# Five waits of the matmul engine: steps moved in three engines' programs, and a last tile that sums in another bank

## The chip, the core and the metric

The kernel runs on one core of a Trainium2 chip. Its engines work side by side: PE (TensorE: matrix products, results in PSUM), DVE (VectorE), ACT (ScalarE), POOL (GpSimd), and SP (SyncE), which here only issues DMAs. Each engine runs its own list of instructions in order, and semaphores are all that ties the lists together. The time is the device time of one execution in microseconds (us), as the median of three runs; less is better.

## What is computed

Attention with pooled keys, and then two MLPs, on 24,576 tokens of 128 channels in two batches:

```python
kv_pool = kv.reshape(B, H // r, r, W // r, r, C).mean(axis=(2, 4))
kv_flat = kv_pool.reshape(B, -1, C) @ w_sr          # 768 keys a batch; keys and values are the same
s = scale * (q @ k.transpose(0, 2, 1)); s = s - s.max(-1, keepdims=True)
a = np.exp(s); a /= a.sum(-1, keepdims=True) + 1e-09
x = a @ v
h = x @ w_in;  g = h * (1.0 / (1.0 + np.exp(-1.702 * h)));  y1 = g @ w_out      # 128 -> 2048 -> 128
h = np.maximum(y1 @ w_in2, 0.0);                            y  = (h * h) @ w_out2
```

Everything is float32. Each product is made of three passes of PE (`three_passes`, L315): each operand is split into a rounded part (`_hi`) and the rest (`_lo`), and hi*hi, lo*hi and hi*lo are summed in PSUM.

## The kernel before

The tokens go in 48 tiles of 512. Channels lie on the partitions, tokens in the free dimension. There are two MLPs, each with 16 blocks of 128 hidden units; two blocks are a *pair*, and 8 pairs (p = 0 to 7) a *half*. In a half PE makes the hidden values of a pair (`up`, into `h_bank[p % 2]`), ACT applies the gelu (first MLP) or relu and square (second MLP) into `act_full`, DVE splits them into `act_hi` (a CAST) and `act_lo` (a TENSOR_TENSOR), and three pairs later (`LAG`) PE adds them up (`down`), in `y1_bank` for the first MLP and in `yx_bank` for the second. These two are the halves of the PSUM tensor `sums`. `yx_bank` also takes the sum of the attention (`value`). `up` waits until ACT has read the bank's pair before (`h_read`), `down` until DVE has split its pair (`act_split`).

The order of every engine is written out by hand, in one function for each engine. The 46 middle tiles run in `iterations` (L213): `first_half(t)` carries the first MLP of tile t + 1, `second_half(t)` the second MLP of tile t and the scores of tile t + 3, and both carry the values of tile t + 2. Ahead of it stands a prologue, with the first tiles' attention, the first MLP of tile 0 (`first_pair(-1, p)`), the second MLP of tile 0 (`second_pair(0, p)`) and the first MLP of tile 1 (`first_pair(0, p)`). Behind it stands the last tile's second MLP.

A tile's attention takes these steps. PE: `score(a, j)` for each quarter j of tile a, into `s_bank`. DVE: `row_max`. ACT: `exp`, into `probs`. DVE: `turn(a, j)`, a transpose of each 32x32 block, and `invert(a)` after the last `exp`. SP: `move_turned(a)`, which waits for `invert(a)`, and then for all four `turn(a, j)`, and issues 16 DMAs that finish the transpose, into `pt_lo`; behind them it fetches the inverse sums, `inv_b`. ACT and DVE: `split_pt_hi`, `split_pt_lo`, in three pieces. PE: `value(a, c)`, six of them. DVE: `scale_x(a)`. ACT: `split_x_hi(a)`. POOL: `split_x_lo(a)`, behind which PE can start that tile's first MLP. POOL also splits the queries (`split_q_lo`) and, early on, the weights (`split_w`).

The keys of the second batch are made in the `first_half` of tile 21 (`project=True`), in six units, each a small product of PE into `s_bank` (`project_unit`), `kv_hi` on ACT and `kv_lo` on DVE. Here they stand behind pairs 1 to 6. `s_bank` is then wanted by the next score, ahead of which PE waits for the sixth `kv_lo` (L573).

In the last tile, `down` must not write `yx_bank` before ACT has copied the tile before out of it (`copy_y2`, behind the square of pair 2). The last pair is handled whole, as every other.

Of the kernel before, what the change touches and what calls it, by code (L numbers as in the profile page):

```python
# [17 lines left out]
TILES = BATCHES * N  # L18
# [34 lines left out]
def attention_mlp_mlp(nc: bass.Bass, q_t, kv_t, w_sr, w_all, eye, inv_row, y_t):  # L53
    ctx = ExitStack()
    with ctx:
# [6 lines left out]
        def sem(name):  # L62
            return ctx.enter_context(nc.semaphore(name))
# [122 lines left out]
        y1_hi_done = sem("y1_hi_done")  # L186
        y1_lo_done = sem("y1_lo_done")
        y2_copied = sem("y2_copied")

        block = ctx.enter_context(nc.Block())  # L190

# [122 lines left out]
        def _(pe):  # L314
# [75 lines left out]
            def source(m):  # L390
                return in_hi[m][:, :], in_lo[m][:, :]
# [40 lines left out]
            def second_half(t, src, free_sum, before=0, half=None):  # L432
                pe.wait_ge(y1_lo_done, t + 1)
                for p in range(PAIRS):
                    pair(1, before, p, second_pair(t, p), src, free_sum, half)
# [83 lines left out]
                pair(0, None, p, first_pair(-1, p), source(0), lambda: None, between_up, early_w(0))  # L519
            pe.wait_ge(w_lo_done, W_CHUNKS // 2)  # L520
            for p in range(PAIRS - LAG, PAIRS):
                if p == PAIRS - 1:
                    value(1, 0, 0)
                    value(1, 1, 0)
                for e in range(2):
                    down(0, 2 * p + e, first_pair(-1, p))
            for c in range(2, KC):
                value(1, c, 0)
            next_score(2, 2)

# [22 lines left out]
            def iteration(t, values, scores, load=False, chunk=False, project=False, last_scores=False):  # L553
                last = isinstance(t, int) and t == TILES - 2

                def between_first(p, e):
                    if project and 1 <= p <= 6 and e == 2:
                        if p == 1:
                            pe.wait_ge(exp_done, SUB * N)
                        project_unit(1, p - 1)  # L560
                    if values is not None and (p, e) == (PAIRS - 1, 2):
                        value(t + 2, 0, values)

                def between_second(p, e):
# [12 lines left out]

            iterations(pe, iteration)
            last = TILES - 1
            second_half(last, source(0), lambda: pe.wait_ge(y2_copied, last), before=1)  # L580
            for p in range(PAIRS - LAG, PAIRS):
                for e in range(2):
                    down(1, 2 * p + e, second_pair(last, p))

        @block.scalar
        def _(act):
# [82 lines left out]
                act.wait_ge(h_done, readers + 1)  # L669
                nc.scalar.activation(to, y1_bank, ACT.Copy).then_inc(y1_hi_done, 1)  # L670

            def copy_y2(t):
                act.wait_ge(act_used, second_pair(t, PAIRS))
                positive(act, y_stored, 16 * t)
                nc.scalar.activation(y_out, yx_bank, ACT.Copy).then_inc(y2_copied, 1)

            def first_half(t, values, scores, project=False):
                first = isinstance(t, int) and t == 1
                for p in range(PAIRS):
                    gelu(p, first_pair(t, p))  # L680
                    if project and 1 <= p <= 6:
                        kv_hi(1, p - 1)
                    if first and p == 1:
                        y1_hi(1, first_pair(0, PAIRS - 1), first_pair(0, PAIRS - 1), in_hi[1][:, :])
                    elif not first and p == 0:
                        y1_hi(t, first_pair(t - 1, PAIRS - 1), second_pair(t - 1, PAIRS - 1), in_hi[1][:, :])
                    elif not first and p == 2:
                        copy_y2(t - 1)
                    if values is not None and p == 5:
                        split_pt_hi(t + 2, 0)  # L690
                    if values is not None and p >= 6:
                        split_pt_hi(t + 2, 2 * (p - 5))
# [79 lines left out]
            for p in range(PAIRS):  # L772
                gelu(p, first_pair(0, p))
                if p == 2:
                    copy_y2(0)
                if p < 3:
                    split_pt_hi(2, 2 * p)
                if p == 3:
                    split_q_hi(4)
                if p == 6:  # L780
                    split_x_hi(2, second_pair(0, PAIRS), 0)

            def iteration(t, values, scores, load=False, chunk=False, project=False, last_scores=False):
# [2 lines left out]

            iterations(act, iteration)
            last = TILES - 1
            for p in range(PAIRS):
                rectify(p, second_pair(last, p), PAIRS * last + p)  # L790
                square(p, second_pair(last, p))
                if p == LAG - 1:
                    copy_y2(last - 1)
            copy_y2(last)

        @block.vector
        def _(dve):
# [90 lines left out]
            def first_half(t, values, scores, chunk=False, project=False):  # L888
                first = isinstance(t, int) and t == 1
                if values is not None:  # L890
                    invert(t + 2)
                for p in range(PAIRS):
                    if p == PAIRS - 1 and scores is not None:
                        row_max(t + 3, 0, score_view(s_bank))
                    split_gelu(t, p)
                    if project and 1 <= p <= 6:
                        kv_lo(1, p - 1)
# [62 lines left out]
            for p in range(PAIRS):  # L960
                if p == 2:
                    next_max(2, 0)
                if p == 6:
                    next_max(2, 1)
                split_gelu(-1, p)
                if p == 6:
                    split_pt_lo(1, 0)
            split_pt_lo(1, 2)
            split_pt_lo(1, 4)
            turn(2, 0)  # L970
# [4 lines left out]
            for p in range(PAIRS):  # L975
                if p == 1:
                    next_max(2, 3)
                if p == 2:
                    turn(2, 2)
                    turn(2, 3)  # L980
                if 4 <= p <= 6:
                    next_max(3, p - 3)
                split_square(0, p)
                if p == 2:
                    next_max(3, 0)
                    invert(2)
            for p in range(PAIRS):
                if p == 6:
                    scale_x(2)
                split_gelu(0, p)  # L990
                if p < 3:
                    split_pt_lo(2, 2 * p)
                if 3 <= p <= 6:
                    turn(3, p - 3)
# [3 lines left out]
                second_half(t, values, scores)  # L998

            iterations(dve, iteration)  # L1000
            for p in range(PAIRS):
                split_square(TILES - 1, p)

        @block.gpsimd
        def _(pool):
# [71 lines left out]
```

## Time and profile before

| | |
|---|---|
| time, median of 3 runs | 2544.69 us (2544.58 to 2544.72) |
| the profiled execution | 2544.58 us, of which the span of instructions is 2542.8 us |
| PE busy | 2521.2 us, 99% of the span |
| DVE busy | 2168.6 us, 85% |
| ACT busy | 1721.0 us, 68% |
| POOL busy | 172.3 us, 7% |
| PE waited for DVE `act_lo` | 3.0 us in 4 waits |
| PE waited for DVE `v_lo` (kv_lo of the second batch) | 1.6 us in 1 |
| PE waited for ACT `probs` (exp) | 1.4 us in 3 |
| PE waited for ACT `w_raw` (copy_y2 of the last tile but one) | 1.3 us in 1 |
| PE waited for POOL `in_lo` (split_x_lo of tile 2) | 1.1 us in 1 |

Times within the trace are counted from the first instruction. A row of the timeline has the start and the duration of one instruction, and in brackets how long its engine was idle before it and what ended that. A PE row's duration includes the way through the array: in an unbroken run products of 512 columns start every 0.23 us, while each is shown as 0.39 us long. [...]

### The profile page before, as it was taken

The page shows a single profiled execution, that of the slowest core. Times are in us where ns is not written, and L with a number is a line of the kernel's source. Part 1 is how long each engine was busy: PE and PEld are TensorE (multiplying, and loading weights), DVE is VectorE, ACT ScalarE, POOL GpSimd, SP SyncE. Part 2 cuts the span into 40 slices and gives each one's busy share as a digit, 9 for nine tenths or more (in the row PEclk, how much of TensorE's full clock was granted, in tenths as well). Part 3 has the DMA queues.
Part 4 walks back from the last instruction along what each step waited for, and adds up shares of the span by engine and source line. Part 5 has one row for each costly group of instructions (what it writes and reads, how often), then busy time and mean ns, then how long its engine had stood idle before and what let it go on. Part 6 is the DMA issues. An engine that isn't in the chain of part 4 may idle for free.

```text
span 2542.8 us, 34547 instructions
## 1 busy us (share of the span) xinstructions
PE 2521.2 (99%) x11352; PEld 2112.6 (83%) x11352; DVE 2168.6 (85%) x2285; ACT 1721.0 (68%) x1984; POOL 172.3 (7%) x132
## 2 busy tenths in 40 slices
PE   8999999999999999999999999999999999999999
PEld 7788888888888888888888888888888888888887
DVE  8888888888888888888888888888888888888876
ACT  5666667666766667666676667666676667666666
POOL 6100000000000000000000000000000000000000
PEclk9999999999999999999999999999999999999999
DMA  6122111221122111211112111221112111221110
GB/s 217 34 63 74 45 45 47 73 61 45 45 62 59 38 37 39 66 44 38 38 42 67 40 37 37 56 56 37 37 42 66 41 37 37 55 56 37 34 38 9
DMA packets 69830, 129.23 MB, mean 51 GB/s; under 512 B 21920, under 2 KB 22176, under 8 KB 69792
## 3 DMA queue, kind: packets, MB, share of 16 engines
q1 hardware_dynamic: 69504, 128.61, 18.8%
q8 instruction: 21, 0.34, 0.1%
q10 hardware_dynamic: 288, 0.13, 0.0%
q14 instruction: 17, 0.14, 0.0%
HBM read 42.07 MB, written 12.68 MB: 22 GB/s over the span
## 4 chain that ended last, share of the span: by engine, by line
PE 96%; DVE 2%; ACT 1%; issue 1%; DMA 0%; SPq 0%; POOL 0%; ACTq 0%; DVEq 0%
PE sums L316 16%; PE sums L318 16%; PE sums L317 16%; PE h_bank L316 13%; PE h_bank L318 13%; PE h_bank L317 13%; PE s_bank L316 3%; PE s_bank L317 3%; PE s_bank L318 3%; DVE act_hi L865 0%; DVE act_lo L858 0%; DVE pooled L802 0%; DMA act_full<-kv_t 0%; DVE pt_lo L839 0%; ACT act_full L653 0%
## 5 line engine op out<-in xcount | busy, mean ns | idle before, releaser
L858 DVE TENSOR_TENSOR act_lo<-act_full,act_hi 128x1024 fp32r<-128x1024 f32 x768 | 992.1, 1292 | 28.1 <-ACT act_hi L641 1.8
L865 DVE CAST act_hi<-act_full 128x1024 fp32r<-128x1024 f32 x764 | 573.3, 750 | 197.3 <-ACT act_full L664 116.8
L653 ACT ACTIVATE act_full<-h_bank 128x1024 f32<-128x1024 f32 x384 | 394.8, 1028 | 390.4 <-PE h_bank L318 385.7
L316 PE MATMUL sums<-act_hi,w_hi 128*128 128x512 f32 x1536 | 598.3, 390 | 4.4 <-DVE act_lo L858 3.0
L318 PE MATMUL sums<-act_lo,w_hi 128*128 128x512 f32 x1536 | 599.5, 390 | 0.0
L316 PE MATMUL h_bank<-in_hi,w_hi 128*128 128x512 f32 x1532 | 598.2, 390 | 1.1 <-POOL in_lo L1023 1.1
L317 PE MATMUL sums<-act_hi,w_lo 128*128 128x512 f32 x1536 | 597.6, 389 | 0.0
L318 PE MATMUL h_bank<-in_lo,w_hi 128*128 128x512 f32 x1532 | 596.3, 389 | 0.0
L317 PE MATMUL h_bank<-in_hi,w_lo 128*128 128x512 f32 x1532 | 596.1, 389 | 0.0
L659 ACT ACTIVATE relu<-h_bank 128x1024 f32<-128x1024 f32 x384 | 392.6, 1022 | 188.0 <-PE h_bank L318 187.8
L664 ACT ACTIVATE act_full<-relu 128x1024 f32<-128x1024 f32 x384 | 407.6, 1062 | 10.6
L316 PEld LDWEIGHTS sums<-act_hi,w_hi 128*128 128x128 f32 x1536 | 288.3, 188 | 66.5 <-DVE act_lo L858 4.9
L318 PEld LDWEIGHTS sums<-act_lo,w_hi 128*128 128x128 f32 x1536 | 288.3, 188 | 60.2
L317 PEld LDWEIGHTS sums<-act_hi,w_lo 128*128 128x128 f32 x1536 | 288.3, 188 | 59.9
L318 PEld LDWEIGHTS h_bank<-in_lo,w_hi 128*128 128x128 f32 x1532 | 287.6, 188 | 60.7
L316 PEld LDWEIGHTS h_bank<-in_hi,w_hi 128*128 128x128 f32 x1532 | 287.6, 188 | 56.4 <-POOL in_lo L1023 1.6
L317 PEld LDWEIGHTS h_bank<-in_hi,w_lo 128*128 128x128 f32 x1532 | 288.1, 188 | 54.7
L622 ACT ACTIVATE probs<-s_bank,neg_max 128x768 f32<-128x768 f32 x187 | 168.7, 902 | 155.0 <-DVE neg_max L818 154.1
L839 DVE TENSOR_TENSOR pt_lo<-pt_lo,pt_hi 128x1024 fp32r<-128x1024 f32 x141 | 172.4, 1223 | 77.7 <-ACT pt_hi L629 77.7
L1023 POOL TENSOR_TENSOR in_lo<-x_full,in_hi 128x512 fp32r<-128x512 f32 x48 | 66.9, 1394 | 1872.1 <-ACT in_hi L646 1872.1
L834 DVE STREAM_TRANSPOSE turned<-probs 128x768 f32<-128x768 f32 x188 | 182.4, 971 | 0.3 <-ACT probs L622 0.2
L818 DVE TENSOR_REDUCE neg_max<-s_bank 128x1 f32<-128x768 f32 x187 | 177.8, 951 | 4.4 <-PE s_bank L318 3.4
(125 smaller groups left out, 1848.8 us busy)
## 6 DMA issues: line engine op xcount, KB each, us to landing
pt_lo<-turned SPq DMA_DIRECT2D x752, 96.0 KB, 2.2
inv_b<-inv_row SPq DMA_DIRECT2D x48, 256.0 KB, 4.3
y_t<-w_raw SPq DMA_DIRECT2D x48, 256.0 KB, 4.1
q_raw<-q_t SPq DMA_DIRECT2D x46, 256.0 KB, 4.0
kv_late<-kv_t SPq DMA_DIRECT2D x13, 512.0 KB, 4.8
relu<-w_all SPq DMA_DIRECT2D x8, 256.0 KB, 4.5
probs<-kv_t SPq DMA_DIRECT2D x3, 512.0 KB, 9.1
turned<-kv_t SPq DMA_DIRECT2D x3, 512.0 KB, 11.4
```

The source lines that it names most:

```text
L316: nc.tensor.matmul(out, w_parts[0], m_parts[0], start=start, stop=False)
L317: nc.tensor.matmul(out, w_parts[1], m_parts[0], start=False, stop=False)
L318: return nc.tensor.matmul(out, w_parts[0], m_parts[1], start=False, stop=stop)
L622: nc.scalar.activation(probs[:, j, :].rearrange("p (h k) -> p h k", h=2), view, ACT.Exp, bias=neg_max[:, j:j + 1], accum_out=row_sum[:, j: ...
L653: nc.scalar.activation(act_full[:, p % 2, :], h_bank[p % 2][:, :], ACT.Gelu_apprx_sigmoid)\
L659: nc.scalar.activation(relu[:, p % 2, :], h_bank[p % 2][:, :], ACT.Relu).then_inc(h_read, 1)
L664: nc.scalar.activation(act_full[:, p % 2, :], relu[:, p % 2, :], ACT.Square)\
L818: nc.vector.tensor_reduce(neg_max[:, j:j + 1], view, axis=AX.XY, op=ALU.max, negate=True).then_inc(neg_max_done, 1)
L834: nc.vector.transpose(turned[:, :, :, j, :], probs[:, j, :].rearrange("p (c g u) -> p g c u", c=KC, g=GROUPS)).then_inc(turned_done, 1)
L839: nc.vector.tensor_tensor(pt_lo[:, :, c:c + 2, :], pt_lo[:, :, c:c + 2, :].bitcast(F32), pt_hi[:, :, c:c + 2, :].bitcast(F32), ALU.subtrac ...
L858: nc.vector.tensor_tensor(act_lo[p % 4][:, :], act_full[:, p % 2, :], act_hi[p % 4][:, :].bitcast(F32), ALU.subtract).then_inc(act_split, 1)
L865: nc.vector.tensor_copy(act_hi[p % 4][:, :], act_full[:, p % 2, :]).then_inc(act_hi_done, 1)
```

## The change

1. **Pair 7 of the first MLP of tile 0.** On DVE, the first piece of `split_pt_lo(1, 0)` goes behind the split of pair 7. On PE, `value(1, 0)` and `value(1, 1)` go behind the `down` of pair 7.
2. **Transposes.** In the second MLP of tile 0, DVE's `turn(2, 2)` goes ahead of pair 1's split, `invert(2)` ahead of pair 2's, and `turn(2, 3)` behind pair 4's.
3. **x.** In the first MLP of tile 1, `scale_x(2)` on DVE and `split_x_hi(2)` on ACT go one pair ahead.
4. **Second batch's projection.** The six units stand behind pairs 0 to 5 rather than 1 to 6, on PE, ACT and DVE.
5. **Last tile.** Its second MLP sums in `y1_bank`, so no wait for `copy_y2` of the tile before is left. The last pair's relu, square, cast and subtraction run in halves of 512 columns, each with semaphores of its own, and PE's last two `down` wait for one half each.

`copy_y2` also waits for its store first and for the sum second, in place of the other way round.

```diff
@@ prologue, PE
             for p in range(PAIRS - LAG, PAIRS):
-                if p == PAIRS - 1:
-                    value(1, 0, 0)
-                    value(1, 1, 0)
                 for e in range(2):
                     down(0, 2 * p + e, first_pair(-1, p))
-            for c in range(2, KC):
+            for c in range(KC):
                 value(1, c, 0)
             next_score(2, 2)
@@ iteration, PE (ACT's kv_hi and DVE's kv_lo likewise)
-                    if project and 1 <= p <= 6 and e == 2:
-                        if p == 1:
+                    if project and p < KV_UNITS and e == 2:
+                        if p == 0:
                             pe.wait_ge(exp_done, SUB * N)
-                        project_unit(1, p - 1)
+                        project_unit(1, p)
@@ last tile, PE
-            second_half(last, source(0), lambda: pe.wait_ge(y2_copied, last), before=1)
-            for p in range(PAIRS - LAG, PAIRS):
-                for e in range(2):
-                    down(1, 2 * p + e, second_pair(last, p))
+            def last_down(f):
...
+                return three_passes(y1_bank, (w_hi[:, w], w_lo[:, w]),
+                                    (act_hi[f // 2 % 4][:, half], act_lo[f // 2 % 4][:, half]),
+                                    f == 0, f == FC - 1)
+            pe.wait_ge(y1_lo_done, last + 1)
+            for f in range(FC):
+                n = second_pair(last, f // 2)
+                if f % 2 == 0:
+                    pe.wait_ge(h_read, n - 1)
+                up_end = last_up(f, n)
+                if f == FC - 2:
+                    up_end.then_inc(last_block_done, 1)
+                elif f % 2 == 1:
+                    up_end.then_inc(h_done, 1)
+                if f < 2 * LAG:
+                    down(1, f - 2 * LAG + FC, n - LAG)
+                    continue
...
+            for f in range(FC - 2 * LAG, FC):
+                if f < FC - 2:
...
+                else:
+                    pe.wait_ge(last_split, f - FC + 3)
+                down_end = last_down(f)
@@ last tile, ACT
-            for p in range(PAIRS):
+            for p in range(PAIRS - 1):
...
+            for e in range(2):
+                half = slice(512 * e, 512 * e + 512)
+                if e == 0:
+                    act.wait_ge(last_block_done, 1)
+                else:
+                    act.wait_ge(h_done, n + 1)
+                nc.scalar.activation(relu[:, p % 2, half], h_bank[p % 2][:, half], ACT.Relu).then_inc(last_relu_done, 1)
+                act.wait_ge(last_relu_done, e + 1)
+                nc.scalar.activation(act_full[:, p % 2, half], relu[:, p % 2, half], ACT.Square)\
+                    .then_inc(last_square_done, 1)
+            copy_y2(last, y1_bank)
@@ prologue, ACT
-                if p == 6:
+                if p == 5:
                     split_x_hi(2, second_pair(0, PAIRS), 0)
@@ prologue, DVE
                 split_gelu(-1, p)
-                if p == 6:
-                    split_pt_lo(1, 0)
+            split_pt_lo(1, 0)
             split_pt_lo(1, 2)
@@
             for p in range(PAIRS):
                 if p == 1:
                     next_max(2, 3)
+                    turn(2, 2)
                 if p == 2:
-                    turn(2, 2)
-                    turn(2, 3)
+                    invert(2)
                 if 4 <= p <= 6:
                     next_max(3, p - 3)
                 split_square(0, p)
                 if p == 2:
                     next_max(3, 0)
-                    invert(2)
+                if p == 4:
+                    turn(2, 3)
             for p in range(PAIRS):
-                if p == 6:
+                if p == 5:
                     scale_x(2)
                 split_gelu(0, p)
@@ last tile, DVE: pair 7's CAST and TENSOR_TENSOR on 512 columns each, twice
```

DVE's order at the end of the first MLP of tile 0, before. `act_lo2` is the split of pair 6, `act_hi3` and `act_lo3` that of pair 7, `pt_lo` a piece of `split_pt_lo(1, c)`:

```order
L818 TENSOR_REDUCE neg_max<-s_bank 128x1
L858 TENSOR_TENSOR act_lo2<-act_full,act_hi2 128x1024
L839 TENSOR_TENSOR pt_lo<-pt_lo,pt_hi 128x4x256
L865 CAST act_hi3<-act_full 128x1024
L858 TENSOR_TENSOR act_lo3<-act_full,act_hi3 128x1024
L839 TENSOR_TENSOR pt_lo<-pt_lo,pt_hi 128x4x256 x2
```

And now:

```order
L871 TENSOR_REDUCE neg_max<-s_bank 128x1
L911 TENSOR_TENSOR act_lo2<-act_full,act_hi2 128x1024
L918 CAST act_hi3<-act_full 128x1024
L911 TENSOR_TENSOR act_lo3<-act_full,act_hi3 128x1024
L892 TENSOR_TENSOR pt_lo<-pt_lo,pt_hi 128x4x256 x3
```

One subtraction of `pt_lo` has gone from ahead of pair 7's split to behind it.

DVE's order in the second MLP of tile 0, from pair 0's `act_lo0` to pair 4's `act_lo0`, before (`turned` is a `turn`, `guarded` and `inv_sum` are `invert(2)`, `neg_max` is a `row_max`):

```order
L858 TENSOR_TENSOR act_lo0<-act_full,act_hi0 128x1024
L818 TENSOR_REDUCE neg_max<-s_bank 128x1
L865 CAST act_hi1<-act_full 128x1024
L858 TENSOR_TENSOR act_lo1<-act_full,act_hi1 128x1024
L834 STREAM_TRANSPOSE turned<-probs 128x24x32 x2
L865 CAST act_hi2<-act_full 128x1024
L858 TENSOR_TENSOR act_lo2<-act_full,act_hi2 128x1024
L818 TENSOR_REDUCE neg_max<-s_bank 128x1
L823 TENSOR_SCALAR guarded<-row_sum 128x4
L826 RECIPROCAL inv_sum<-guarded 128x4
L865 CAST act_hi3<-act_full 128x1024
L858 TENSOR_TENSOR act_lo3<-act_full,act_hi3 128x1024
```

And now, from the same instruction on:

```order
L911 TENSOR_TENSOR act_lo0<-act_full,act_hi0 128x1024
L871 TENSOR_REDUCE neg_max<-s_bank 128x1
L887 STREAM_TRANSPOSE turned<-probs 128x24x32
L918 CAST act_hi1<-act_full 128x1024
L911 TENSOR_TENSOR act_lo1<-act_full,act_hi1 128x1024
L876 TENSOR_SCALAR guarded<-row_sum 128x4
L879 RECIPROCAL inv_sum<-guarded 128x4
L918 CAST act_hi2<-act_full 128x1024
L911 TENSOR_TENSOR act_lo2<-act_full,act_hi2 128x1024
L871 TENSOR_REDUCE neg_max<-s_bank 128x1
L918 CAST act_hi3<-act_full 128x1024
L911 TENSOR_TENSOR act_lo3<-act_full,act_hi3 128x1024
```

The first transpose has moved ahead of pair 1's split, the second is out of this piece: it stands behind pair 4's split, two row maxima and two pairs further on.

## Rows read from the trace of the kernel before

**Rows 1.** Who PE waited for (total us, times, longest us), one row of eleven.

```profile
PE sums L316 <- DVE act_lo L858: 3.0, 4, 1.2
```

**Rows 2.** Timeline of PE at pair 7 (start us, us, instruction, idle before).

```profile
65.66 0.40 PE L318 MATMUL sums<-pt_lo,v_hi 128*128 128x512 f32 x1
67.28 0.50 PE L316 MATMUL sums<-act_hi,w_hi 128*128 128x512 f32 x1 [1.23 <-DVE act_lo L858]
67.62 0.40 PE L317 MATMUL sums<-act_hi,w_lo 128*128 128x512 f32 x1
```

**Rows 3.** Timelines of DVE and of POOL in the same stretch.

```profile
61.28 1.45 DVE L858 TENSOR_TENSOR act_lo<-act_full,act_hi 128x1024 fp32r<-128x1024 f32 x1
...
64.20 1.77 DVE L865 CAST act_hi<-act_full 128x1024 fp32r<-128x1024 f32 x1
66.00 1.22 DVE L858 TENSOR_TENSOR act_lo<-act_full,act_hi 128x1024 fp32r<-128x1024 f32 x1
...
61.59 1.60 POOL L1016 CAST w_hi<-relu 128x512 fp32r<-128x512 f32 x1
63.27 2.15 POOL L1018 TENSOR_TENSOR w_lo<-relu,w_hi 128x512 fp32r<-128x512 f32 x1
```

**Rows 4.** Timelines of DVE, POOL, ACT and PE in tile 0's second MLP.

```profile
78.66 0.96 DVE L818 TENSOR_REDUCE neg_max<-s_bank 128x1 f32<-128x768 f32 x1 [0.29 <-PE s_bank L318]
...
80.26 2.20 DVE L858 TENSOR_TENSOR act_lo<-act_full,act_hi 128x1024 fp32r<-128x1024 f32 x1
...
79.87 1.50 POOL L1010 TENSOR_TENSOR q_lo<-q_raw,q_hi 128x512 fp32r<-128x512 f32 x1 [5.00 <-ACT q_hi L603]
...
85.25 1.03 ACT L659 ACTIVATE relu<-h_bank 128x1024 f32<-128x1024 f32 x1 [0.71 <-PE h_bank L318]
87.06 0.90 ACT L622 ACTIVATE probs<-s_bank,neg_max 128x768 f32<-128x768 f32 x1 [0.78 <-DVE guarded L823]
...
88.11 0.44 PE L316 MATMUL s_bank<-k_hi,q_hi 128*128 128x384 f32 x1 [0.84 <-ACT probs L622]
```

**Rows 5.** Timelines of DVE and POOL where a transpose runs beside POOL.

```profile
40.15 0.97 DVE L834 STREAM_TRANSPOSE turned<-probs 128x768 f32<-128x768 f32 x1
...
40.03 1.29 POOL L1023 TENSOR_TENSOR in_lo<-x_full,in_hi 128x512 fp32r<-128x512 f32 x1 [0.95 <-ACT in_hi L646]
```

**Rows 6.** SP's issue of `move_turned(2)`, landing of its DMAs, and their readers.

```profile
87.64 10.36 SPq L235 DMA_DIRECT2D pt_lo<-turned  x16
...
DMA to landing us min/median/max: 2.1/2.2/2.2
...
103.26 1.05 ACT L629 ACTIVATE pt_hi<-pt_lo 128x1024 fp32r<-128x1024 f32 x1
...
106.83 0.39 PE L316 MATMUL h_bank<-in_hi,w_hi 128*128 128x512 f32 x1
```

**Rows 7.** Timelines of DVE, POOL and PE at tile 2's x.

```profile
121.99 1.02 DVE L853 TENSOR_TENSOR x_full<-sums,inv_b 128x512 f32<-128x512 f32 x1
...
123.75 2.25 POOL L1023 TENSOR_TENSOR in_lo<-x_full,in_hi 128x512 fp32r<-128x512 f32 x1 [10.12 <-ACT in_hi L646]
...
126.05 0.50 PE L316 MATMUL h_bank<-in_hi,w_hi 128*128 128x512 f32 x1 [1.14 <-POOL in_lo L1023]
```

**Rows 8.** Timeline of PE behind the projection.

```profile
1193.63 0.44 PE L316 MATMUL s_bank<-k_hi,q_hi 128*128 128x384 f32 x1 [1.55 <-DVE v_lo L811]
```

**Rows 9.** Timelines of PE, ACT and DVE in the last tile.

```profile
2521.34 0.50 PE L316 MATMUL sums<-act_hi,w_hi 128*128 128x512 f32 x1 [1.33 <-ACT w_raw L675]
...
2538.08 0.50 PE L316 MATMUL sums<-act_hi,w_hi 128*128 128x512 f32 x1 [0.80 <-DVE act_lo L858]
...
2520.71 0.58 ACT L675 ACTIVATE w_raw<-sums 128x512 f32<-128x512 f32 x1
...
2533.91 1.03 ACT L659 ACTIVATE relu<-h_bank 128x1024 f32<-128x1024 f32 x1 [0.59 <-PE h_bank L318]
...
2534.08 1.22 DVE L858 TENSOR_TENSOR act_lo<-act_full,act_hi 128x1024 fp32r<-128x1024 f32 x1
```

More of the change, by code:

```diff
@@ L188, in attention_mlp_mlp @@
         y2_copied = sem("y2_copied")
+        last_block_done = sem("last_block_done")
+        last_relu_done = sem("last_relu_done")
+        last_square_done = sem("last_square_done")
+        last_hi_done = sem("last_hi_done")
+        last_split = sem("last_split")
         block = ctx.enter_context(nc.Block())
@@ L579, in _, with last_up @@
             last = TILES - 1
-            second_half(last, source(0), lambda: pe.wait_ge(y2_copied, last), before=1)
-            for p in range(PAIRS - LAG, PAIRS):
-                for e in range(2):
-                    down(1, 2 * p + e, second_pair(last, p))
+            def last_up(f, n):
+                w = slice(2 * FF + 128 * f, 2 * FF + 128 * f + 128)
+                half = slice(f % 2 * 512, f % 2 * 512 + 512)
+                return three_passes(h_bank[f // 2 % 2][:, half], (w_hi[:, w], w_lo[:, w]), source(0), True, True)
+            def last_down(f):
+                w = slice(3 * FF + 128 * f, 3 * FF + 128 * f + 128)
+                half = slice(f % 2 * 512, f % 2 * 512 + 512)
+                return three_passes(y1_bank, (w_hi[:, w], w_lo[:, w]),
[14 more added lines that the diff above has]
+                    continue
+                if f % 2 == 0:
+                    pe.wait_ge(act_split, n - LAG + 1)
+                down_end = last_down(f - 2 * LAG)
+                if f % 2 == 1:
+                    down_end.then_inc(act_used, 1)
+            for f in range(FC - 2 * LAG, FC):
+                if f < FC - 2:
+                    if f % 2 == 0:
+                        pe.wait_ge(act_split, second_pair(last, f // 2) + 1)
+                else:
+                    pe.wait_ge(last_split, f - FC + 3)
+                down_end = last_down(f)
+                if f % 2 == 1:
+                    down_end.then_inc(act_used, 1)
         @block.scalar
@@ L670, in y1_hi, with copy_y2 @@
                 nc.scalar.activation(to, y1_bank, ACT.Copy).then_inc(y1_hi_done, 1)
-            def copy_y2(t):
+            def copy_y2(t, bank=yx_bank):
+                positive(act, y_stored, 16 * t)
                 act.wait_ge(act_used, second_pair(t, PAIRS))
-                positive(act, y_stored, 16 * t)
-                nc.scalar.activation(y_out, yx_bank, ACT.Copy).then_inc(y2_copied, 1)
+                nc.scalar.activation(y_out, bank, ACT.Copy).then_inc(y2_copied, 1)
             def first_half(t, values, scores, project=False):
@@ L680, in first_half @@
                     gelu(p, first_pair(t, p))
-                    if project and 1 <= p <= 6:
-                        kv_hi(1, p - 1)
+                    if project and p < KV_UNITS:
+                        kv_hi(1, p)
                     if first and p == 1:
@@ L793, in _ @@
                     copy_y2(last - 1)
-            copy_y2(last)
+            p, n = PAIRS - 1, second_pair(last, PAIRS - 1)
+            act.wait_ge(square_done, PAIRS * TILES - 2)
+            act.wait_ge(act_split, n - 1)
+            for e in range(2):
[9 more added lines that the diff above has]
+            copy_y2(last, y1_bank)
         @block.vector
@@ L895, in first_half @@
                     split_gelu(t, p)
-                    if project and 1 <= p <= 6:
-                        kv_lo(1, p - 1)
+                    if project and p < KV_UNITS:
+                        kv_lo(1, p)
                     if first and p == 1:
@@ L1000, in _ @@
             iterations(dve, iteration)
-            for p in range(PAIRS):
+            for p in range(PAIRS - 1):
                 split_square(TILES - 1, p)
+            p, n = PAIRS - 1, second_pair(TILES - 1, PAIRS - 1)
+            dve.wait_ge(act_used, n - 3)
+            for e in range(2):
+                half = slice(512 * e, 512 * e + 512)
+                dve.wait_ge(last_square_done, e + 1)
+                nc.vector.tensor_copy(act_hi[p % 4][:, half], act_full[:, p % 2, half]).then_inc(last_hi_done, 1)
+                dve.wait_ge(last_hi_done, e + 1)
+                nc.vector.tensor_tensor(act_lo[p % 4][:, half], act_full[:, p % 2, half],
+                                        act_hi[p % 4][:, half].bitcast(F32), ALU.subtract).then_inc(last_split, 1)
         @block.gpsimd
```

## The prediction

> **What bounds the kernel now.** I read the shares of busy time first: PE is busy for 99% of the span, so only what PE waits for, or the work it is given, can move the time. PE's instructions are the same in number and shape before and after, so its work stays. Next I read the list of who waited for whom; [rows 1] is its row with the most waits, and the reader is to see that PE's waits are few and short. Then I read PE's timeline at each. A wait costs a little more than the idle time that the row shows. In [rows 2] the last product starts at 65.66, the next one would start 0.23 us later, at 65.89, and starts at 67.28: 1.39 us are lost, not the 1.23 of the bracket, since a product's shown duration runs on while the next one could already start. The product behind it follows 0.34 rather than 0.23 us later, which is 0.11 more. So each wait costs its idle time, 0.16 for this overlap (1.39 - 1.23), and 0.11 for the restart: idle plus 0.27. To see what a moved step does, I read DVE, ACT, POOL and SP beside PE at that place, and count an offset from before: how much later (+) or earlier (-) PE stands in the changed kernel.
>
> **1. Pair 7.** Before, PE ran two value steps (six products, 1.4 us) and then waited until DVE's `act_lo` ended at 67.23 [rows 2, 3]. Now the two steps come behind, so PE starts to wait 1.4 us earlier and has to do them afterwards. This gains only if pair 7's split ends more than 1.4 us earlier. What is taken from in front of it filled DVE from the end of pair 6's `act_lo`, 61.28 + 1.45 = 62.73, to the cast at 64.20, 1.5 us [rows 3], but POOL stands in the way. In [rows 3] the two engines take turns: POOL's cast starts at 61.59, but needs 1.60 us and ends at 63.19, 0.46 behind the end of DVE's `act_lo` (62.73). DVE's cast starts at 64.20, takes 1.77 us, and ends 0.55 behind the end of POOL's subtraction (65.42). An instruction issued while the other engine holds the turn ends a nearly full duration behind the other's end. With these steps the new order gives: POOL's cast ends at 63.19; DVE's cast, issued at 62.7, ends at 63.74; POOL's subtraction ends about 1.15 behind that (65.42 is 1.2 behind the start of DVE's cast, 64.20), at 64.89; DVE's `act_lo`, issued at 63.78, ends 1.09 behind that, as 82.46 is behind 81.37 in [rows 4]: at 65.98. PE goes on at 66.03, 1.25 us earlier than before, and has 1.4 us more to do. Offset **+0.14**: this edit gains nothing. Were POOL out of the way, `act_lo` would end at 64.6 and PE gain 1.2; the other end is a full wait more for POOL, +0.5.
>
> [...] By a rule of shared bandwidth both engines would run at about half speed, the split would end near 66.9, and the edit would lose 1.1 us.
>
> **2. Transposes.** Before, PE waited three times for `exp` in this half, once for the split of pair 1. The order now puts a transpose (0.97 us) ahead of pair 1's cast. A transpose does not take turns with POOL: in [rows 5] both have their undisturbed 0.97 and 1.29 us though they overlap. So POOL's `split_q_lo(3)`, which before began at 79.87, behind DVE's cast, and was held up [rows 4], now runs through from 80.01 to 81.30, and the cast, issued at 80.6, ends 0.55 behind it, at 81.85. `act_lo` then takes 1.22 and ends at 83.11. Before it ended at 82.46 [rows 4]. PE's `down` goes on 0.65 later: offset **+0.65**. The next wait is that for `exp(3, 0)`. Before, it waited for `guarded`, that is for `invert(2)`, behind the row maximum [rows 4]. `invert` is now early, and the maximum ends at 86.1. What comes late next is ACT's relu of pair 4, ahead of it in ACT's order. It waits for PE's `up` of pair 4, starts at 85.25 + 0.66 = 85.91, ends at 86.94, and `exp` follows in 0.9 (they overlap by 0.1; its accumulator row ends it) and ends at 87.83. PE's score starts at 87.88 and not at 88.11 [rows 4]. Offset **-0.23**. The scores behind it go by the same chain (relu, exp, score) as before and keep it. Bounds: -1.1 if nothing of that wait were left, 0 if `exp` were as late as before.
>
> **The price of a step that only seems to be out of the way.** `turn(2, 3)` now ends late. SP issues the 16 DMAs of `move_turned(2)` only behind all four transposes. Before, it waited for `invert(2)` last and started at 87.64 [rows 6]. Now `turn(2, 3)` stands behind the maximum of score (3, 1) and the split of pair 4: that maximum starts 1.4 behind the score's start (six products of 0.17 and the way out), and maximum, cast, `act_lo` and transpose take 0.9 + 0.7 + 1.2 + 0.9, so it ends at 87.88 + 5.1 = 93.0. SP starts there, 5.4 us later than before. The last DMA is issued 9.8 behind the first and lands 2.2 us later [rows 6], at 105.0. Its first reader is ACT's `pt_hi`, which ran at 103.26 [rows 6] and would now run at 103.0. It is held for 2 us, and the gelu of pair 1 is behind it in ACT's order: `pt_hi` and gelu take 1.97 together, so the gelu ends at 107.0. PE's `up` of pair 3 needs that bank and would start at 106.83 - 0.23 = 106.60 [rows 6]. It starts at 107.04: 0.44 and 0.1 for the restart, offset **+0.31**. Later pairs have room. The end above: 1.6 more if the DMAs need 13.6 us as a batch can; below: none.
>
> **3. x.** Before, `scale_x` ended at 123.01, POOL's subtraction at 126.00, and PE lost 1.14 + 0.27 = 1.41 [rows 7]. PE would have gone on at 126.05 - 1.30 = 124.75, with the offset 125.06. Now `scale_x` follows the transpose of pair 4, a pair earlier, and behind the last value step, which PE ends near 119.8; so it ends near 120.9, ACT's copy at 121.5, and POOL, held by DVE's `act_lo` as before, is done near 123.9, 1.2 us in time. The whole 1.41 goes: offset **-1.10**. A full POOL instruction's delay (1.3) would leave 0.1 of it.
>
> **4. Projection.** 1.55 us idle and 0.27 make 1.82 [rows 8]. The sixth `kv_lo` was one pair too late for the score. A pair on PE is 12 products of 0.23, 2.7 us, so it now comes 2.7 to 3 us earlier, 1 us ahead of the score. What PE wants next, `value` and the next `exp`, has room of 1 us or more. The units cost PE the same. Offset **-2.92**. Bounds: 1.0 to 1.82.
>
> **5. Last tile.** The wait for `w_raw` [rows 9] is 1.33 + 0.27 = 1.60. In its place `down` waits for pair 0's split alone, as every other `down` does without a pause. Offset **-4.52**. The last wait, for pair 7's `act_lo`, is 0.80 + 0.27 = 1.07 [rows 9]. In halves: an ACT instruction of 512 columns takes 0.58, against 1.03 for 1024, and ACT is free at 2533.91 - 0.59 = 2533.3 of the old time [rows 9]. So relu, square, relu, square end at 2534.55 for the first half and 2535.8 for the second. DVE is free at 2535.30 [rows 9]; cast and subtraction of a half take an estimated 0.4 and 0.65 (half of 0.69 and 1.22 and a little), so the halves are ready at 2536.4 and 2537.4, and PE wants them at 2538.08 - 0.96 = 2537.12 and, three products on, at 2537.81. Both are in time by 0.4 or more, and the whole 1.07 goes: **-5.59**. If half instructions cost as much as whole ones, DVE would end at 2539.15 and PE's last block start at 2539.2, 0.3 later than now (2538.88 by [rows 9] and three products), rather than 1.07 earlier.
>
> The sum is made against the profiled execution, 2544.58 us (span 2542.8 and 1.8 around it), 0.11 below the median shown: 2544.58 - 5.59 = **2539.0 us**.
>
> **Rivals.** (A) Everything asked for is got: no POOL in the way at 1 and 2, DMAs in time. It adds 0.5 to 1.5: **2537.9**. For it: POOL's rows are rough; against: the turns in [rows 3] are regular. (B) The DMAs or halves disappoint: landing 1.6 us later, or the last pair not gaining: **2540.4**. (C) The gain of x or of the projection goes to the next wait in line: **2540.6**, since each holds 1.4 to 1.8. For it: DVE is 85% busy; against: DVE idles before `pt_lo` in that stretch. (D) Slower: `move_turned(2)`. Behind its slack each us of delay costs PE a us. From 5.6 us more than forecast, that is a landing behind 110.5, the kernel is slower than before. It needs DMAs that are issued every 1.0 us rather than 0.65 [rows 6]; at 1.3 each it is 9.8 us more, **2548.8**. Against: SP does nothing else then. A pause of PE could also cost clock, but the one at pair 7 (1.6 us idle) is no longer than that of [rows 8], behind which products run at the same pace.
>
> **How the numbers follow.** Forecast 0.56, A 0.18, B 0.13, C 0.10, D 0.03. A gain of over 0.2% (about what can be told from no change here) means below 2539.60. The forecast's own range, 2538.3 to 2539.8, lies below that for nine tenths; A is below, B, C and D are above. Faster 0.50 + 0.18 = 0.68 and a little of B, 0.70; slower 0.02; the rest, 0.28, within 0.2%. The range takes in A, B and most of C: 2537.5 to 2540.7.
>
> **What would show it.** Right: no PE wait for `v_lo`, `in_lo` or `w_raw`; one for `act_lo` at pair 7 of about 1.6 us idle; one for `act_lo` near 83 that is longer than before; ACT idle for 2 us before the first `pt_hi` of tile 2 and a short wait of PE for `h_bank` behind it, at 107; the last two `down` without pause. Wrong: pair 7's split ending at 65 or earlier, the 16 DMAs landing before 103, or a wait in the iterations that was not there.

## The result, and the profile after

The changed kernel takes **2539.91 us** (median of 19 runs, 2539.83 to 2540.29), the kernel before 2544.69 us in the runs beside them (2544.52 to 2544.89). The ratio is 0.9981, with a 95% interval of 0.9975 to 0.9987: 4.8 us faster. The forecast was 2539.0 us, 0.9 too low, and its range, 2537.5 to 2540.7, holds the time. The gain of 0.19% lies just short of the 0.2% that the prediction took as a bound (2539.60 us): it gave 0.70 to more than that, and 0.28 to what came. The time is also 0.1 above what the prediction calls the forecast's own range, 2538.3 to 2539.8. The profiled execution took 2539.88 us, with a span of 2538.1 us. PE is busy for 2520.1 us of it, 99%, and its granted clock is at full level in all 40 slices, as before (mean 1.000 in both).

The list of who PE waited for in the changed kernel (total us, times, longest us):

```profile
PE sums L322 <- DVE act_lo L911: 3.1, 3, 1.6
PE h_bank L515 <- ACT in_hi L686: 0.9, 1, 0.9
PE sums L322 <- ACT w_raw L715: 0.7, 1, 0.7
...
PE s_bank L322 <- ACT probs L662: 0.5, 2, 0.3
...
PE h_bank L322 <- ACT act_full L693: 0.2, 1, 0.2
```

The waits for `v_lo` and for `in_lo` are gone. `act_lo` has one wait less than in [rows 1], yet about the same total (3.1 for 3.0), and its longest is now 1.6. `w_raw` is still there, but as a reading of the timeline shows, it is another wait: the one in the last tile is gone, and one at 109 us has come. PE's timeline at the places that changed:

```profile
66.04 0.50 PE L322 MATMUL sums<-act_hi,w_hi 128*128 128x512 f32 x1 [1.60 <-DVE act_lo L911]
...
83.18 0.50 PE L322 MATMUL sums<-act_hi,w_hi 128*128 128x512 f32 x1 [0.98 <-DVE act_lo L911]
...
87.88 0.44 PE L322 MATMUL s_bank<-k_hi,q_hi 128*128 128x384 f32 x1
...
106.96 0.50 PE L322 MATMUL h_bank<-in_hi,w_hi 128*128 128x512 f32 x1 [0.23 <-ACT act_full L693]
...
109.31 0.50 PE L322 MATMUL sums<-pt_hi,v_hi 128*128 128x512 f32 x1 [0.69 <-ACT w_raw L715]
109.65 0.40 PE L323 MATMUL sums<-pt_hi,v_lo 128*128 128x512 f32 x1
...
1191.72 0.33 PE L322 MATMUL s_bank<-k_hi,q_hi 128*128 128x384 f32 x1
...
2534.15 0.39 PE L322 MATMUL sums<-act_hi,w_hi 128*128 128x512 f32 x1
...
2534.60 0.39 PE L324 MATMUL sums<-act_lo,w_hi 128*128 128x512 f32 x1
```

Both kernels give PE the same 11,352 matmuls, so the start of the n-th one can be set against the n-th of before. That gives an offset for every place, which the prediction's offsets can be read against (where parts 1 and 4 change the order of the products, it is taken behind the moved piece):

| place | forecast | measured |
|---|---|---|
| behind pair 7's wait | +0.14 | +0.16 |
| behind pair 1's split (83 us) | +0.65 | +0.67 |
| score (3, 1) (88 us) | -0.23 | -0.23 |
| behind the late DMAs (107 us) | +0.31 | +0.24 |
| first product of `value(2, 0)` and restart (109 us) | +0.31 | **+1.23** |
| tile 2's first MLP (126 us) | -1.10 | -0.17 |
| behind the projection | -2.92 | -2.02 |
| last tile, behind pair 0's `down` | -4.52 | -3.62 |
| last products | -5.59 | -4.72 |

One step is wrong, at 109 us, by 0.99. All others come within 0.1 of their forecast.

ACT's timeline of the changed kernel there:

```profile
102.09 1.03 ACT L693 ACTIVATE act_full<-h_bank 128x1024 f32<-128x1024 f32 x1
104.94 1.06 ACT L669 ACTIVATE pt_hi<-pt_lo 128x1024 fp32r<-128x1024 f32 x1 [1.82 <-DMA pt_lo<-turned]
105.90 1.01 ACT L693 ACTIVATE act_full<-h_bank 128x1024 f32<-128x1024 f32 x1
106.81 1.05 ACT L669 ACTIVATE pt_hi<-pt_lo 128x1024 fp32r<-128x1024 f32 x1
107.75 1.01 ACT L693 ACTIVATE act_full<-h_bank 128x1024 f32<-128x1024 f32 x1
108.66 0.60 ACT L715 ACTIVATE w_raw<-sums 128x512 f32<-128x512 f32 x1
```

The first `pt_hi` of tile 2 waits for the DMAs, as forecast: 1.82 us. Behind it ACT runs without a gap through gelu, `pt_hi`, gelu, and `copy_y2(0)` (L715), which ends at 109.26. `value(2, 0)` begins a new sum in `yx_bank`, and so waits until `copy_y2(0)` has read the one before. In the kernel before, that copy ended at 107.92, and PE began `value(2, 0)` at 108.19:

```profile
107.33 0.59 ACT L675 ACTIVATE w_raw<-sums 128x512 f32<-128x512 f32 x1
...
108.19 0.39 PE L316 MATMUL sums<-pt_hi,v_hi 128*128 128x512 f32 x1
```

It had 0.27 us of slack, or 0.22 without the 0.05 that the hand-over takes (109.26 to 109.31), and stood four instructions of ACT behind the one that the DMAs hold up. The copy now ends 1.34 later, and PE itself comes 0.24 later: 1.34 - 0.24 - 0.22 is 0.88, and with the 0.11 for the restart it is the 0.99 that the table shows.

DVE's, POOL's and SP's timelines of the changed kernel:

```profile
62.70 1.07 DVE L918 CAST act_hi<-act_full 128x1024 fp32r<-128x1024 f32 x1
63.80 2.19 DVE L911 TENSOR_TENSOR act_lo<-act_full,act_hi 128x1024 fp32r<-128x1024 f32 x1
...
79.69 0.97 DVE L887 STREAM_TRANSPOSE turned<-probs 128x768 f32<-128x768 f32 x1
80.58 1.28 DVE L918 CAST act_hi<-act_full 128x1024 fp32r<-128x1024 f32 x1
81.90 1.23 DVE L911 TENSOR_TENSOR act_lo<-act_full,act_hi 128x1024 fp32r<-128x1024 f32 x1
...
91.96 0.97 DVE L887 STREAM_TRANSPOSE turned<-probs 128x768 f32<-128x768 f32 x1
...
2532.64 0.42 DVE L1061 CAST act_hi<-act_full 128x512 fp32r<-128x512 f32 x1
2533.09 0.69 DVE L1063 TENSOR_TENSOR act_lo<-act_full,act_hi 128x512 fp32r<-128x512 f32 x1
```

```profile
61.61 1.61 POOL L1078 CAST w_hi<-relu 128x512 fp32r<-128x512 f32 x1
63.30 1.61 POOL L1080 TENSOR_TENSOR w_lo<-relu,w_hi 128x512 fp32r<-128x512 f32 x1
...
80.02 1.30 POOL L1072 TENSOR_TENSOR q_lo<-q_raw,q_hi 128x512 fp32r<-128x512 f32 x1 [5.00 <-ACT q_hi L643]
```

```profile
92.96 10.35 SPq L241 DMA_DIRECT2D pt_lo<-turned  x16
...
DMA to landing us min/median/max: 2.1/2.2/2.2
```

At pair 7 the cast takes 1.07 and the subtraction 2.19 us, against 1.77 and 1.22 in [rows 3]: the split begins 1.5 us earlier and ends 1.23 us earlier. At pair 1, `turn(2, 2)` and POOL's `q_lo` overlap at 0.97 and 1.30 us, as in [rows 5] to 0.01, and the cast, which starts within `q_lo`, takes 1.28 us and ends 0.54 behind it. The second transpose ends at 92.93, and SP starts there, 5.3 us later than in [rows 6].

### The profile page after: what moved, and what is told of

Same layout as the page of the kernel before. It is cut to its first block, busy times and chain, and to the rows that moved or that the text cites. A ratio compares the mean times of both kernels' runs of the same rounds, so it can differ in the third digit from the quotient of the medians.

```text
span 2538.1 us, 34549 instructions
## 1 busy us (share of the span) xinstructions
PE 2520.1 (99%) x11352; PEld 2112.6 (83%) x11352; DVE 2168.3 (85%) x2287; ACT 1720.6 (68%) x1986; POOL 170.7 (7%) x132
## 4 chain that ended last, share of the span: by engine, by line
PE 97%; DVE 1%; ACT 0%; SPq 0%; DMA 0%; issue 0%; ACTq 0%
PE sums L322 16%; PE sums L324 16%; PE sums L323 16%; PE h_bank L322 14%; PE h_bank L324 13%; PE h_bank L323 13%; PE s_bank L322 3%; PE s_bank L323 3%; PE s_bank L324 3%; DVE act_lo L911 0%; SPq L241 0%; DVE pooled L855 0%; DMA act_full<-kv_t 0%; DVE act_hi L918 0%; DVE neg_max L871 0%
```

## The experiments

Each is the changed kernel with one edit (the last with two), or the kernel before with one part of the change. Each was timed beside the kernel before, at 2544.66 to 2544.74 us there. In the short diffs, - is the changed kernel (in experiment 7 the kernel before).

**1. The copy ahead of the second gelu.** `e1_copy_first`, on ACT:

```diff
             for p in range(PAIRS):
                 gelu(p, first_pair(0, p))
-                if p == 2:
+                if p == 1:
                     copy_y2(0)
```

> The changed kernel with one step moved: ACT's copy_y2(0) stands behind the gelu of pair 1, ahead of the second pt_hi, and no longer behind the gelu of pair 2. Theory: the pause of PE at 109.3 in the changed kernel (0.69 us idle, 0.85 by starts, and 0.1) was the wait of value(2, 0) for that copy, pushed back by the late DMAs. Then it is gone and the time falls by 0.96 to 2538.95, and the pause for h_bank at 107 stays. Rival: value is held by pt_lo, and the copy was only the last of two; then a pause of 0.3 or more stays and the time is 2539.5 or above.

Measured: 2538.97 us (2538.81 to 2539.23), 0.94 less than the changed kernel. Its ACT and PE rows:

```profile
104.87 1.06 ACT L669 ACTIVATE pt_hi<-pt_lo 128x1024 fp32r<-128x1024 f32 x1 [1.83 <-DMA pt_lo<-turned]
105.84 1.01 ACT L693 ACTIVATE act_full<-h_bank 128x1024 f32<-128x1024 f32 x1
106.74 0.59 ACT L715 ACTIVATE w_raw<-sums 128x512 f32<-128x512 f32 x1
...
108.40 0.39 PE L322 MATMUL sums<-pt_hi,v_hi 128*128 128x512 f32 x1
108.63 0.40 PE L323 MATMUL sums<-pt_hi,v_lo 128*128 128x512 f32 x1
```

The DMAs are as late as before, ACT still waits 1.83 us for them, and PE runs through `value(2, 0)` without a pause. So the copy's place in ACT's order is what the step missed, and it is worth the 0.9 us.

**2. The transpose a pair earlier.** `e2_turn_pair3`, on DVE:

```diff
-                if p == 4:
+                if p == 3:
                     turn(2, 3)
```

> The changed kernel with DVE's turn(2, 3) behind the split of pair 3 rather than pair 4. Theory: the two pauses of PE at 107 (0.48) and 109.3 (0.96) both come from the 16 DMAs, which SP may not issue before that transpose. SP starts at 89.0, the last one lands at 101, before ACT asks at 103.0; both pauses go, and the time is 2539.91 - 1.44 = 2538.47. Rival: the transpose now in front of the maximum of score (3, 1) pushes the chain of exp and score back, and gives 0.5 or more of it away: 2539.0 or above.

Measured: 2538.44 us (2538.31 to 2538.72), 1.47 less. SP's and ACT's rows:

```profile
89.00 10.35 SPq L241 DMA_DIRECT2D pt_lo<-turned  x16
...
103.05 1.05 ACT L669 ACTIVATE pt_hi<-pt_lo 128x1024 fp32r<-128x1024 f32 x1
...
107.11 0.59 ACT L715 ACTIVATE w_raw<-sums 128x512 f32<-128x512 f32 x1
```

SP starts 4 us earlier, and `pt_hi` has no idle time before it. Both waits of PE, at 107 and 109, are gone, with nothing in their place: the transpose does fit behind pair 3's split.

**3. Pair 7 put back.** `e3_pair7_back` undoes part 1 on PE and DVE:

```diff
             for p in range(PAIRS - LAG, PAIRS):
+                if p == PAIRS - 1:
+                    value(1, 0, 0)
+                    value(1, 1, 0)
...
-            for c in range(KC):
+            for c in range(2, KC):
@@ DVE
-            split_pt_lo(1, 0)
+                if p == 6:
+                    split_pt_lo(1, 0)
```

> The changed kernel with part 1 (pair 7) undone on PE and DVE. Theory: that part cost 0.14 us, as PE's longer wait and the two value steps behind it outweigh the split that comes earlier; undone, PE's wait for act_lo is again 1.23 us idle at 67.3, score (2, 2) starts 0.14 earlier, and the time is 2539.8. Rival: the part gained what it was for, 1 us; then 2540.9.

Measured: 2539.82 us (2539.68 to 2540.61). That is 0.09 less than the changed kernel, too little to tell from nothing in the times. In its trace PE stands 0.11 us earlier from pair 7 on, as the offset of +0.16 has it: part 1 brings nothing.

**4. POOL out of the way.** `e4_pool_late` lets POOL begin the last weights' chunk only behind `split_pt_lo(1, 4)`, the third and last piece of that split:

```diff
@@ POOL, the loop over the weights
+                if n == W_CHUNKS - 1:
+                    pool.wait_ge(pt_lo_done, 3)
```

> The changed kernel with one wait added on POOL: the last chunk of weights is split only when all three pieces of split_pt_lo(1, c) are done, so POOL is idle beside the split of pair 7. Theory: VectorE's cast and subtraction of pair 7 took 1.07 and 2.19 us instead of 0.69 and 1.22 because POOL's instructions alternate with them. Without POOL they end at 64.65 and PE goes on at 64.7 rather than 66.04: the time falls by 1.34, to 2538.57. Rival: DVE was held by something else in that stretch (ACT, DMA); then the durations and the time stay, 2539.9. A second rival: the weights, now ready near 70, hold ACT's first relu (it starts at 74.4): then 2539 or more.

Measured: 2538.58 us (2538.51 to 2539.04), 1.33 less. DVE, POOL and PE:

```profile
62.72 0.69 DVE L918 CAST act_hi<-act_full 128x1024 fp32r<-128x1024 f32 x1
63.45 1.23 DVE L911 TENSOR_TENSOR act_lo<-act_full,act_hi 128x1024 fp32r<-128x1024 f32 x1
...
68.40 0.61 POOL L1078 CAST w_hi<-relu 128x512 fp32r<-128x512 f32 x1 [6.72 <-DVE pt_lo L892]
69.09 1.30 POOL L1080 TENSOR_TENSOR w_lo<-relu,w_hi 128x512 fp32r<-128x512 f32 x1
...
64.73 0.50 PE L322 MATMUL sums<-act_hi,w_hi 128*128 128x512 f32 x1 [0.27 <-DVE act_lo L911]
```

Alone, the cast takes 0.69 us, not 1.07, and the subtraction 1.23, not 2.19: the split ends at 64.68 rather than 65.99, and all of it comes back as time (1.31 in the offset of PE). So POOL's chunk is what kept the split from ending sooner. It is not shown that part 1 would gain without POOL, since no run holds POOL back with DVE's and PE's order of before. By an estimate from the rows it would not. Before, the first piece of `pt_lo` stood in front of the cast, also beside POOL and longer for it (1.62 us, and 1.22 in experiment 4):

```profile
62.65 1.62 DVE L839 TENSOR_TENSOR pt_lo<-pt_lo,pt_hi 128x1024 fp32r<-128x1024 f32 x1
```

At DVE's durations without POOL (1.22, 0.69 and 1.23) the old order would end pair 7's split near 65.8, by an estimate from these rows. PE's value steps last until 65.89 [rows 2], so PE would hardly wait: nearly the whole 1.50 (1.23 and 0.27) would come back, against the 1.15 by which PE in this run is ahead of the kernel before at that place.

**5. The transposes put back.** `e5_turns_back` undoes part 2:

```diff
@@ DVE, the second MLP of tile 0
                 if p == 1:
                     next_max(2, 3)
-                    turn(2, 2)
                 if p == 2:
-                    invert(2)
+                    turn(2, 2)
+                    turn(2, 3)
...
                 if p == 2:
                     next_max(3, 0)
-                if p == 4:
-                    turn(2, 3)
+                    invert(2)
```

> The changed kernel with part 2 (transposes and invert in tile 0's second MLP) undone on DVE, all else as changed. Theory: part 2 gained 0.37 us up to score (3, 1) and lost 0.48 and 0.96 to the late DMAs behind it, a net loss of 1.09; undone, PE waits again for exp(3, 0), 0.84 us idle near 88.2, and the pauses at 107 and 109 are gone: 2538.8. Rival: the gain of 1.1 us of x depends on the earlier transposes; then it is lost again and the time is 2540 or more.

Measured: 2538.76 us (2538.68 to 2538.99), 1.15 less. So part 2 as a whole is a loss. The offsets of the changed kernel split it: +0.51 at pair 1's split, -0.90 at `exp(3, 0)`, +0.47 at the DMAs, +0.99 at the copy, together +1.07.

**6. The last pair whole.** `e10_whole_last_pair` keeps the last tile's sum in `y1_bank` but handles pair 7 as every other: the halves' instructions on ACT and DVE are replaced by whole ones, and PE's last two `down` wait for `act_split`.

> The changed kernel with the last tile's last pair whole again (relu, square, cast, subtraction of 1024 columns, PE waits once for both), the other bank kept. Theory: the halves gained 1.07, all of the wait for act_lo at the end: 2540.98, and PE idle 0.80 before the last six products. Rival: half instructions cost nearly what whole ones do and gained less than 0.5: 2540.4 or less.

Measured: 2541.04 us (2540.87 to 2541.44), 1.13 more. PE's row:

```profile
2534.31 0.50 PE L322 MATMUL sums<-act_hi,w_hi 128*128 128x512 f32 x1 [0.80 <-DVE act_lo L893]
```

The wait of [rows 9] is back with its 0.80 us, and costs 1.13 with overlap and restart (1.07 by the reckoning; PE stands 0.98 later in the two traces).

**7. Three parts alone, in the kernel before.** `e7_last_tile_only` has part 5 alone, together with the changed order of the two waits in `copy_y2`, `e8_x_only` part 3 and `e9_projection_only` part 4. The last two:

```diff
@@ e8, ACT and DVE likewise
-                if p == 6:
+                if p == 5:
                     scale_x(2)
@@ e9, PE (ACT and DVE likewise)
-                    if project and 1 <= p <= 6 and e == 2:
-                        if p == 1:
+                    if project and p < KV_UNITS and e == 2:
+                        if p == 0:
...
-                        project_unit(1, p - 1)
+                        project_unit(1, p)
```

> The kernel before with part 5 alone (last tile in the other bank, last pair in halves, copy_y2 with its waits in the other order). Theory: the parts add up, since each takes a pause of PE out of a run that is otherwise bound by PE: 1.60 + 1.07 less than before, 2542.0. Rival: parts 3 and 4 are what gives the last tile its slack, so it gains less by itself: 2542.6 or more.

> The kernel before, with part 3 alone: scale_x(2) and split_x_hi(2) one pair ahead in the first MLP of tile 1; all else as before. Theory (each edit's gain is its own, idle time and restart): PE's wait for POOL's in_lo, 1.14 + 0.27 = 1.41 us, goes, and nothing behind it takes its place: 2544.7 - 1.4 = 2543.3 us. Rival (the next step in line eats it, or it needed the earlier edits): PE waits for ACT's in_hi or for the next split in its place, and the time stays at or above 2544.2 us.

> The kernel before, with part 4 alone: the six units of the second batch's projection behind pairs 0 to 5, all else as before. Theory: PE's wait for the sixth v_lo, 1.55 + 0.27 = 1.82 us, goes, and no other wait in tile 21 takes its place: 2544.7 - 1.8 = 2542.9 us. Rival (an earlier unit disturbs exp or the values of the next tile): a new wait near 1190 us of 0.8 us or more, and a time of 2543.7 us or above.

Measured: 2542.03 us (2541.84 to 2542.26) for the last tile, 2543.27 (2543.14 to 2543.38) for x, 2542.84 (2542.70 to 2543.09) for the projection: gains of 2.6, 1.5 and 1.9. In e8 `scale_x` ends at 120.60 and POOL's subtraction at 123.62, while PE's first product behind that wait starts at 124.79. In the list of waits of e8 the one for `in_lo` is gone, in that of e9 the one for `v_lo`, and the others are within 0.1 us of before, but for `pooled` in the first 25 us (2.6 and 2.7 for 3.1), ahead of either edit. The timelines of DVE and POOL in e8:

```profile
119.54 1.06 DVE L853 TENSOR_TENSOR x_full<-sums,inv_b 128x512 f32<-128x512 f32 x1 [0.45 <-PE sums L318]
...
121.34 2.28 POOL L1023 TENSOR_TENSOR in_lo<-x_full,in_hi 128x512 fp32r<-128x512 f32 x1 [7.67 <-ACT in_hi L646]
```

The parts add up. 2.63 + 1.47 + 1.90 is 6.0; part 2 costs 1.15 (experiment 5) and part 1 nothing (experiment 3): 4.85, where 4.78 was measured.

**8. Both faults mended.** `e6_turn3_pool_late` holds POOL's last chunk as in 4, has `turn(2, 2)` and `invert(2)` behind pair 1's split rather than around it, and `turn(2, 3)` behind pair 3's:

```diff
@@ DVE, the second MLP of tile 0
                 if p == 1:
                     next_max(2, 3)
-                    turn(2, 2)
                 if p == 2:
+                    turn(2, 2)
                     invert(2)
...
-                if p == 4:
+                if p == 3:
                     turn(2, 3)
```

> A version made from the findings: the changed kernel with POOL's last weight chunk late (as in e4_pool_late) and DVE's order in tile 0's second MLP written anew: turn(2, 2) and invert(2) behind pair 1's split, turn(2, 3) behind pair 3's. Theory: pair 7 gives 1.34; pair 1's split ends as before the change (0.61 pause and not 1.13), score (3, 1) starts 0.66 earlier than before the change, the DMAs are in time: against the kernel before -1.20 - 0.66 - 1.41 - 1.82 - 1.60 - 1.07 = -7.76, 2536.9. Rival: gains overlap, as a stall removed lets PE run into the next one, and less than half of the 3.0 us against the changed kernel comes: 2538.4 or more.

Measured: **2536.94 us** (2536.84 to 2537.28), ratio to before 0.9969 (0.9957 to 0.9980). It beats both kernels: 7.7 us below the kernel before, 3.0 below the changed one. Its DVE and SP rows:

```profile
79.16 2.20 DVE L911 TENSOR_TENSOR act_lo<-act_full,act_hi 128x1024 fp32r<-128x1024 f32 x1
81.28 0.97 DVE L887 STREAM_TRANSPOSE turned<-probs 128x768 f32<-128x768 f32 x1
...
87.01 0.97 DVE L887 STREAM_TRANSPOSE turned<-probs 128x768 f32<-128x768 f32 x1
```

```profile
88.01 10.36 SPq L241 DMA_DIRECT2D pt_lo<-turned  x16
```

POOL's `q_lo` still holds up pair 1's subtraction (2.20 us, 1.23 for those behind it). But pair 1's cast no longer stands behind a transpose, the waits for `w_raw` and `act_full` have left its list, and SP starts 0.4 us later than in [rows 6], not 5.3.

## Why the prediction was right, and where it was not

**What bounds it, and what a wait costs.** Right. Idle plus 0.27 held at each wait that went: 1.41 forecast for x and 1.41 measured in the offsets (+1.23 to -0.18), 1.82 and 1.84 for the projection, 1.60 and 1.60 for the last tile's bank, 1.07 and 1.10 for the halves. Of the overlap the traces show that products of 512 columns start 0.23 us apart and are each shown as 0.39 us long; that the difference is the way through the array is the author's reading.

**Pair 7.** Right, step by step. The split was forecast to end at 65.98 and ended at 65.99, PE going on at 66.04. The turns between DVE and POOL that were read from [rows 3] gave both durations (1.04 and 2.20 us forecast, 1.07 and 2.19 measured), and experiment 4 took POOL away and got the 1.2 us that the text had named as the other end (1.33 measured). What that other end leaves out is that without POOL, by the estimate in experiment 4, the old order would have ended its split sooner as well, so those 1.2 us are POOL's and not the edit's. The rival by which both engines would run at about half speed, with the split's end near 66.9, is out: it ended at 65.99.

**Transposes.** Two of three terms were right to 0.02 us: pair 1's split (+0.51 over pair 7's offset) and the scores (-0.90). That `turn(2, 3)` now sets the start of the DMAs was right too: SP at 92.96 for 93.0, the last landing at 104.9 for 105.0, gelu 1's end at 106.91 for 107.0.

**The step that failed** is the next sentence of that part, "Later pairs have room". It followed the delay of ACT only as far as the first reader on PE, `up` of pair 3, and put the cost of everything behind it at nothing. ACT was then 1.7 us late (105.90 for 104.21), and still 1.3 at `copy_y2(0)`, which had 0.27 us of slack. The forecast gave this offset +0.31; it is +1.23. Experiment 1 moved the copy alone and got 0.94 of it back, experiment 2 removed the cause and got all back. The same part does count what is queued behind the waiting instruction, but only `pt_hi` and the gelu of pair 1, rather than all until ACT had caught up. The copy was in view: part 5 is about a wait for the same kind of copy. That the time still lies in the stated range is in part luck: it lies outside the forecast's own 2539.8, and the range reached 2540.7 for the sake of rivals B and C, neither of which came.

**x, projection, last tile.** Right: each gain was whole, in the changed kernel and alone (1.5, 1.9, 2.6). `scale_x` ended 0.9 later than forecast (121.79 for 120.9), since PE's last value step came that much later, but so did the products that want it, and the 1.2 us of room were there (POOL done at 124.81, PE at 125.99). Rival C, by which the next wait would take it, is out by experiment 7. In the halves the estimates were 0.4 and 0.65 for cast and subtraction, measured 0.42 and 0.69. The second half was ready at 2533.78, and PE's last block, the last three products, starts at 2534.15: 0.4 us of room, as forecast.

**The rivals.** A asked for POOL to be out of the way and the DMAs to be in time: neither came, and what A would have brought is now in experiment 8, with 2536.94 us below even its 2537.9. B named a delay of the DMAs of 1.6 us more (the batch at 128.55 us of the kernel before takes 13.6: its last DMA starts at 138.0 and lands 4.1 later); they landed when forecast, and 0.99 was lost through the copy instead. C did not come: no wait took the place of those for `in_lo` and `v_lo`. D did not come either.

## What to carry to other kernels

When a moved step delays one instruction of an engine, follow that engine's order with the delay until an idle gap has swallowed it, and compare every instruction's end with what its readers want, the copies that only free a bank among them: the first reader cost 0.5 us here and the second 1.0. When an engine's split is put earlier, look at which other engine's instructions lengthen it in the new stretch: here holding POOL's work back was worth more (1.3 us, experiment 4) than the reorder itself (0, experiment 3). Waits that lie far apart added up here: the parts tried one by one sum to 4.85 us where 4.78 were measured.

## What the runs showed of the hardware

- Where, in these timelines, a DVE cast or two-input subtraction starts within an instruction of POOL, DVE's row is longer than alone. DVE's cast of 1024 columns takes 0.69 us alone (experiment 4), and 1.07, 1.28 and 1.77 beside POOL, each time ending 0.54 or 0.55 behind POOL's instruction; its subtraction takes 1.23 alone, and 1.44 to 2.20 beside POOL, ending 1.07 to 1.09 behind it. POOL's cast of 512 columns takes 0.61 alone and 1.61 beside DVE. That the two take turns by whole instructions is the author's reading of these durations. A transpose ran beside POOL's `q_lo` at 0.97 and 1.30, as in [rows 5] to 0.01.
- Instructions of half the width took more than half the time: DVE's cast 0.42 for 0.69 and subtraction 0.69 for 1.23, ACT's relu 0.58 for 1.03 and square 0.63 for 1.06. In the last pair the halves still gave 1.1 us, since PE waits for one half at a time and DVE has the second half ready at 2533.78, where the whole split ends at about 2534.26 (0.05 ahead of PE's 2534.31 in experiment 6).
- A pause of PE of 1.60 us (before 66.04 in the changed kernel) left the granted clock at full level, 1.00 from 64 to 68 us: from the second on, the products behind it start 0.23 us apart.
